# Every fourth slot of a fused attention and two-layer kernel does both chunks of the first projection as rounded products

**Profiler page.** The page is one execution under the profiler, slowest core; times in us unless marked ns, Lnnn a source line. Parts: engine busy times, 40 slices in busy tenths (PEclk is TensorE's granted clock), DMA queues, the critical chain, the costliest instruction groups (busy, mean ns, idle before and its releaser), DMA issues.

```text
span 1194.7 us, 16181 instructions
## 1 busy us (share of the span) xinstructions
PE 1180.0 (99%) x4621; PEld 806.0 (67%) x4621; DVE 1060.4 (89%) x1130; ACT 1081.1 (90%) x1325; POOL 656.8 (55%) x497
## 2 busy tenths in 40 slices
PE   8899999999999999999999999999999999999998
PEld 3776666666666666666666666666666666666665
DVE  3799999999999999999999999999999999999940
ACT  4599999999999999999999999999999999999963
POOL 0121566556656655665665665566466566656565
PEclk9989999999999999999999999999999999999999
DMA  9830344344343443433434434444344343344330
GB/s 373 309 96 9 96 103 99 92 108 100 91 104 94 98 101 96 107 89 100 99 95 103 99 95 103 97 100 95 96 105 96 93 107 91 99 102 101 95 83 16
DMA packets 65347, 126.51 MB, mean 106 GB/s; under 512 B 7400, under 2 KB 61480, under 8 KB 63400
## 3 DMA queue, kind: packets, MB, share of 16 engines
q0 software_dynamic: 28224, 48.18, 23.8%
q1 hardware_dynamic: 37096, 78.00, 17.2%
HBM read 23.42 MB, written 6.39 MB: 25 GB/s over the span
## 4 chain that ended last, share of the span: by engine, by line
PE 93%; DVE 2%; ACT 2%; DMA 2%; issue 1%; SPq 0%; DVEq 0%
PE acc L583 28%; PE acc L520 14%; PE hid L556 8%; PE hid L555 8%; PE hid L557 7%; PE hid L501 7%; PE hid L502 7%; PE acc L526 4%; PE acc L524 4%; PE acc L523 4%; DMA work<-kT 1%; PE hid L396 1%; DVE work L843 1%; DVE work L857 1%; DMA work<-v 1%
## 5 line engine op out<-in xcount | busy, mean ns | idle before, releaser
L919 POOL TENSOR_TENSOR work<-work 128x960 f32<-128x960 f32 x208 | 370.9, 1783 | 291.1 <-DVE g_neg L836 154.5
L583 PE MATMUL acc<-work,wout_sb 128*128 128x480 f32 x832 | 368.4, 566 | 0.1
L875 DVE SCALAR_TENSOR_TENSOR work<-work,coef 128x960 f32<-128x960 f32 x208 | 252.5, 1214 | 18.8 <-ACT work L696 18.8
L843 DVE TENSOR_TENSOR work<-work,hid 128x960 f32<-128x960 f32 x208 | 238.9, 1148 | 33.9 <-ACT work L666 31.0
L857 DVE SCALAR_TENSOR_TENSOR work<-work,coef_den 128x960 f32<-128x960 f32 x208 | 260.3, 1251 | 0.0
L848 DVE SCALAR_TENSOR_TENSOR work<-work,coef,hid 128x960 f32<-128x960 f32 x208 | 252.3, 1213 | 6.5
L693 ACT ACTIVATE work<-hid 128x960 f32<-128x960 f32 x208 | 205.4, 987 | 44.8 <-PE hid L557 44.7
L936 POOL DMA_DIRECT2D g_lo<-g_neg x196 | 171.9, 877 | 129.8 <-DMA g_lo<-work 113.0
L583 PEld LDWEIGHTS acc<-work,wout_sb 128*128 128x128 f32 x832 | 157.0, 189 | 102.6 <-issue 89.5
L501 PE MATMUL hid<-q_att,aw_hi 113*128 113x480 f32 x416 | 224.4, 539 | 1.8 <-DVE work L848 1.7
L666 ACT ACTIVATE work<-hid,coef 128x960 f32<-128x960 f32 x208 | 225.2, 1082 | 0.0
(11 more groups left out here) (109 smaller groups left out, 1166.2 us busy)
## 6 DMA issues: line engine op xcount, KB each, us to landing
g_lo<-work SPq DMA_DIRECT2D x196, 240.0 KB, 2.2
g_lo<-g_neg POOLq DMA_DIRECT2D x196, 240.0 KB, 3.3
outT<-y_out SPq DMA_DIRECT2D x26, 240.0 KB, 2.0
work<-v SPq DMA_DIRECT2D x6, 1024.0 KB, 7.8
work<-qT SPq DMA_DIRECT2D x12, 480.0 KB, 3.8
work<-kT SPq DMA_DIRECT2D x5, 1024.0 KB, 7.2
w_in_sb<-w_in SPq DMA_DIRECT2D x2, 1024.0 KB, 10.9
wout_sb<-w_out SPq DMA_DIRECT2D x2, 1024.0 KB, 11.2
```

The source lines that it names most:

```text
L583: mm = nc.tensor.matmul(acc2[:, 0:TILE], wout2_sb[:, 2 * po + c, :], rbuf[:, (j - LAG_OUT2) % R_BUFS, c, :], start=(po == 0 and c == 0), s ...
L843: nc.vector.tensor_tensor(u, u, h, ALU.mult).then_inc(v_ready, 1)
L875: nc.vector.scalar_tensor_tensor(out=u, in0=u, scalar=A0, in1=q, op0=ALU.add, op1=ALU.mult).then_inc(g_ready, 1)
L919: nc.gpsimd.tensor_tensor(r, r, r, ALU.mult).then_inc(sq_ready, 1)
```

**Old kernel.**

- median of 3 runs: 1198.93 us
- profiled execution, its own time: 1196.5 us
- its span in the profile: 1194.7 us
- PE (TensorE products) busy: 1180.0 us, 99%
- DVE (VectorE) busy: 1060.4 us, 89%
- ACT (ScalarE) busy: 1081.1 us, 90%
- POOL (GpSimd) busy: 656.8 us, 55%
- mean granted TensorE clock: 0.996

**Task.**

```python
def sm(a, b):
    s = (1/sqrt(128)) * (a @ b.T); s = s - s.max(-1); e = exp(s)
    return e / (e.sum(-1) + 1e-9)
x = sm(q, agents) @ (sm(agents, k) @ v)          # 12480 tokens, 128 wide, 49 agents

h = x @ w_in1                                    # 128 -> 2048
g = (a0 + a1*h + a2*h^2 + a3*h^3) / (1 + |b0|*|h| + |b1|*h^2 + 1e-6)
x = g @ w_out1                                   # 2048 -> 128, the first projection

h = x @ w_in2                                    # 128 -> 2048
out = (s * max(h, 0)^2 + b) @ w_out2
```

**Change tried.** The plain stretch of the first projection grows from 12 to 20 slots. From slot 28 on, each slot whose buffer is number 0 (every fourth) does its even chunk as three rounded products too. For it the negation, the copy and the accumulating transfer are twice as wide in these slots, and the even chunks' weights are split in slots 7 to 9. To make room, x1 and y_out move into w_in1_sb, which is no longer read then.

```diff
-PLAIN = 12
+PLAIN = 20
+BOTH = (0,)
+SINGLES = [b for b in range(G_BUFS) if b not in BOTH]
+PAIR_FROM = 28
+EVEN_SPLIT_SLOT = 7
...
+        even_hi = sb("even_hi", [128, PAIRS // G_BUFS, len(BOTH), D], F32R)
+        even_neg_hi, even_neg_lo: the same
+        pair_neg = sb("pair_neg", [128, len(BOTH), 2, TILE], F32R)
+        pair_lo = sb("pair_lo", [128, len(BOTH), 2, TILE], F32R)
-        g_neg = sb("g_neg", [128, G_BUFS, TILE], F32R)
-        g_lo = sb("g_lo", [128, G_BUFS, TILE], F32R)
+        g_neg = sb("g_neg", [128, len(SINGLES), 1, TILE], F32R)
+        g_lo = sb("g_lo", [128, len(SINGLES), 1, TILE], F32R)
...
-        x1 = sb("x1", [D, TILE])
+        x1 = w_in1_sb[:, 0:TILE]
-        y_out = sb("y_out", [D, 2, TILE])
+        y_out = w_in1_sb[:, TILE:3 * TILE].rearrange("p (r n) -> p r n", r=2)
...
+        def split_of(first, j, lag):
+            gb = (j - lag) % G_BUFS
+            if gb not in BOTH:
+                return g_neg[:, SINGLES.index(gb)], g_lo[:, SINGLES.index(gb)], 1
+            c0 = 0 if first - lag >= PAIR_FROM else 1
+            return pair_neg[:, BOTH.index(gb), c0:2], pair_lo[:, BOTH.index(gb), c0:2], c0
...   # sync engine: the copy
-                    sp.dma_start(g_lo[:, gb, :].bitcast(F32), ubuf[:, (j - LAG_NEG) % U_BUFS, 1, :]).then_inc(g_copied[gb], 16)
+                    sp.dma_start(low.bitcast(F32), ubuf[:, (j - LAG_NEG) % U_BUFS, c0:2, :]).then_inc(g_copied[gb], 16)
...   # TensorE: the first projection
-                    nc.tensor.matmul(x, wout1_sb[:, 2 * po, :], u[:, 0, :], start=(po == 0), stop=False)
+                    neg, low, c0 = split_of(first, j, LAG_OUT1)
+                    if c0 == 1 or not is_split(first, LAG_OUT1):
+                        nc.tensor.matmul(x, wout1_sb[:, 2 * po, :], u[:, 0, :], start=(po == 0), stop=False)
                     if is_split(first, LAG_OUT1):
+                        c1 = 1 - c0
                         pe.wait_ge(*neg_made(tile, j, LAG_OUT1))
-                        nc.tensor.matmul(x, wout1_neg_hi[:, po, :], g_neg[:, gb, :], start=False, stop=False)
-                        nc.tensor.matmul(x, wout1_neg_lo[:, po, :], g_neg[:, gb, :], start=False, stop=False)
+                        if c0 == 0:
+                            block, side = po // G_BUFS, BOTH.index(gb)
+                            nc.tensor.matmul(x, even_neg_hi[:, block, side, :], neg[:, 0, :], start=(po == 0), stop=False)
+                            nc.tensor.matmul(x, even_neg_lo[:, block, side, :], neg[:, 0, :], start=False, stop=False)
+                        nc.tensor.matmul(x, wout1_neg_hi[:, po, :], neg[:, c1, :], start=False, stop=False)
+                        nc.tensor.matmul(x, wout1_neg_lo[:, po, :], neg[:, c1, :], start=False, stop=False)
                         pe.wait_ge(glo_ready[gb], ring_count(tile, j, LAG_OUT1))
-                        nc.tensor.matmul(x, wout1_hi[:, po, :], g_lo[:, gb, :],
+                        if c0 == 0:
+                            nc.tensor.matmul(x, even_hi[:, block, side, :], low[:, 0, :], start=False, stop=False)
+                        nc.tensor.matmul(x, wout1_hi[:, po, :], low[:, c1, :],
                                          start=False, stop=(po == PAIRS - 1)).then_inc(out1_done, 1)
...   # VectorE (ScalarE alike): the negation
-                    nc.vector.tensor_scalar(g_neg[:, gb, :], ubuf[:, (j - LAG_NEG) % U_BUFS, 1, :], -1.0, None,
+                    nc.vector.tensor_scalar(neg, ubuf[:, (j - LAG_NEG) % U_BUFS, c0:2, :], -1.0, None,
...   # GpSimd: the accumulating transfer
-                    nc.gpsimd.dma_start(g_lo[:, gb, :].bitcast(F32), g_neg[:, gb, :].bitcast(F32),
+                    nc.gpsimd.dma_start(low.bitcast(F32), neg.bitcast(F32),
                                         accum_op=ALU.add).then_inc(glo_ready[gb], 16)
```

More of the change, by code:

```diff
@@ L150, in build @@
         wout1_neg_lo = sb("wout1_neg_lo", [128, PAIRS, D], F32R)
-        g_neg = sb("g_neg", [128, G_BUFS, TILE], F32R)
-        g_lo = sb("g_lo", [128, G_BUFS, TILE], F32R)
+        even_hi = sb("even_hi", [128, PAIRS // G_BUFS, len(BOTH), D], F32R)
+        even_neg_hi = sb("even_neg_hi", [128, PAIRS // G_BUFS, len(BOTH), D], F32R)
+        even_neg_lo = sb("even_neg_lo", [128, PAIRS // G_BUFS, len(BOTH), D], F32R)
+        pair_neg = sb("pair_neg", [128, len(BOTH), 2, TILE], F32R)
+        pair_lo = sb("pair_lo", [128, len(BOTH), 2, TILE], F32R)
+        g_neg = sb("g_neg", [128, len(SINGLES), 1, TILE], F32R)
+        g_lo = sb("g_lo", [128, len(SINGLES), 1, TILE], F32R)
         wout2_sb = sb("wout2_sb", [128, CHUNKS, D])
@@ L223, in build @@
         glo_ready = [sem(f"glo_ready{i}") for i in range(G_BUFS)]
+        even_hi_ready, even_neg_hi_ready, even_neg_lo_ready = sem("even_hi_ready"), sem("even_neg_hi_ready"), sem("even_neg_lo_ready")
         wout1_hi_ready, wout1_neg_hi_ready, wout1_neg_lo_ready = sem("wout1_hi_ready"), sem("wout1_neg_hi_ready"), sem("wout1_neg_lo_ready")
@@ L260, in build @@
         wout1_odd = wout1_sb[:].rearrange("p (o two) d -> p o two d", two=2)[:, :, 1, :]
+        wout1_even = wout1_sb[:].rearrange("p (o s two) d -> p o s two d", s=G_BUFS, two=2)[:, :, BOTH[0]:BOTH[-1] + 1, 0, :]
+        def split_of(first, j, lag):
[4 more added lines that the diff above has]
+            return pair_neg[:, BOTH.index(gb), c0:2], pair_lo[:, BOTH.index(gb), c0:2], c0
         def ring_count(tile, j, lag):
@@ L359, in slot @@
                     gb = (j - LAG_NEG) % G_BUFS
+                    neg, low, c0 = split_of(first, j, LAG_NEG)
                     product = counted(at(1 - LAG_NEG))
@@ L516, in slot @@
                         pe.wait_ge(wout1_neg_lo_ready, 1)
+                        pe.wait_ge(even_hi_ready, 1)
+                        pe.wait_ge(even_neg_hi_ready, 1)
+                        pe.wait_ge(even_neg_lo_ready, 1)
                     if po == 0 and first - LAG_OUT1 >= PAIRS:
@@ L672, in slot @@
                     act.wait_ge(out1_done, at(1 - LAG_OUT1))
+                    if first < BODY:
+                        act.wait_ge(aw_ready, 4)
                     if first >= LAG_OUT1 + PAIRS:
                         act.wait_ge(x1_lo_ready, tile(LAG_OUT1, 0))
-                    nc.scalar.activation(x1[:], acc1[:, 0:TILE], ACT.Copy).then_inc(x1_ready, 1)
+                    nc.scalar.activation(x1, acc1[:, 0:TILE], ACT.Copy).then_inc(x1_ready, 1)
                     nc.scalar.activation(x1_hi[:, par, :], acc1[:, 0:TILE], ACT.Copy).then_inc(x1_hi_ready, 1)
@@ L682, in slot @@
                         act.wait_ge(out1_done, at(1 - LAG_NEG - G_BUFS))
-                    nc.scalar.activation(g_neg[:, (j - LAG_NEG) % G_BUFS, :], ubuf[:, (j - LAG_NEG) % U_BUFS, 1, :], ACT.Copy,
+                    neg, low, c0 = split_of(first, j, LAG_NEG)
+                    nc.scalar.activation(neg, ubuf[:, (j - LAG_NEG) % U_BUFS, c0:2, :], ACT.Copy,
                                          scale=-1.0).then_inc(gneg_ready[1], 1)
@@ L706, in slot @@
                     nc.scalar.activation(wout1_hi[:], wout1_odd, ACT.Copy).then_inc(wout1_hi_ready, 1)
+                if first == EVEN_SPLIT_SLOT:
+                    nc.scalar.activation(even_hi[:], wout1_even, ACT.Copy).then_inc(even_hi_ready, 1)
+                if first == EVEN_SPLIT_SLOT + 2:
+                    act.wait_ge(even_hi_ready, 1)
+                    nc.scalar.activation(even_neg_hi[:], even_hi[:].bitcast(F32), ACT.Copy, scale=-1.0).then_inc(even_neg_hi_ready, 1)
                 if first == W1_SPLIT_SLOT + 2:
@@ L929, in slot @@
                     nc.gpsimd.tensor_tensor(wout1_neg_lo[:], wout1_hi[:].bitcast(F32), wout1_odd, ALU.subtract).then_inc(wout1_neg_lo_ready, 1)
+                if first == EVEN_SPLIT_SLOT + 1:
+                    pool.wait_ge(even_hi_ready, 1)
+                    pool.wait_ge(u_ready, at(1))
+                    nc.gpsimd.tensor_tensor(even_neg_lo[:], even_hi[:].bitcast(F32), wout1_even, ALU.subtract).then_inc(even_neg_lo_ready, 1)
                 if is_split(first, LAG_NEG):
                     gb = (j - LAG_NEG) % G_BUFS
+                    neg, low, c0 = split_of(first, j, LAG_NEG)
                     pool.wait_ge(*neg_made(tile, j, LAG_NEG))
@@ L945, in slot @@
                     pool.wait_ge(x1_hi_ready, tile(LAG_OUT1, 1))
-                    nc.gpsimd.tensor_tensor(x1_lo[:, par, :], x1[:], x1_hi[:, par, :].bitcast(F32), ALU.subtract).then_inc(x1_lo_ready, 1)
+                    nc.gpsimd.tensor_tensor(x1_lo[:, par, :], x1, x1_hi[:, par, :].bitcast(F32), ALU.subtract).then_inc(x1_lo_ready, 1)
             run_slots(pool, slot)
```

**Forecast.** The prediction took TensorE (PE) to bound the kernel: 6.7 us gained in 45 paired slots, 1.2 us given back by eight plain slots, net 5.5 us, 1193.4 us. With small waits it predicted 1193.6 us, range 1190 to 1202.

**Outcome.** Run time stayed within half a per cent, down by 0.18%.

The changed kernel takes 1196.63 us by median (16 runs), against 1198.26 us for the kernel before in the runs beside it: a ratio of 0.9982, 95% interval 0.9976 to 0.9989. The ratio is that of the means; by it the kernel is 2.1 us faster (0.0018 x 1198), while the two medians lie 1.6 us apart. Every "us under before" further on goes by the ratio. The forecast was 5.3 us faster. The profiled execution took 1193.8 us, against 1196.5 before.

A forecast was written before the change was run, and what follows sets the result against it.

The forecast's parts named there:

- What bounds the kernel: In the steady stretch TensorE never rests, 200.00 of 200 us, against 189.29 for VectorE and 190.22 for ScalarE.
- What one paired slot gains: In slots 28, 32 ... 204, three rounded products for one fp32 product gain about 0.15 us each, 6.7 us in 45.
- Eight more plain slots: On TensorE, the longer plain stretch gives 8 x 0.15 = 1.2 us back.
- The hope that VectorE's lighter work there would give some of it back: The first slots may lose less than 1.2 us, as VectorE has less to negate there; no size given.
- VectorE's load: The 0.41 us negation doubles once in four slots, about 4 us in 200; VectorE reaches some 193 of 198.5.
- PE's lead over the others to shrink once, about 1 us, and little waiting after that: Paired slots: doubled transfers turn 2.7 us of slack before TensorE's reader into none; about 1 us lost once.
- The way to the other side: Double transfers land late in every paired slot: 0.3 us wait in 45, 13.5 us against 5.5, 1207 us; slower 0.17.

**Why the prediction was right in direction and too large.**

The kernel became 0.18% faster, 2.1 us by the ratio where 5.3 were forecast. The time lies in the range (1190 to 1202), but the case given most, faster by over 0.3% (0.62), did not come; within 0.3% had been given 0.21. The gain of the products was right, and the waits behind the wider transfers were put too low. Below, the kernel's 208 slots (one for each pair of chunks) are counted on TensorE, and a slot is late when TensorE takes longer over it than is usual at its place.

**What bounds the kernel.** The prediction said that TensorE does, in the steady stretch. Right: it was busy for 199.75 of 200 us, and for 200.00 with the wide transfers made narrow, with VectorE at 192.

**What one paired slot gains.** It said 0.805 - 0.66, about 0.15 us for a plain fp32 product exchanged for three rounded ones, 6.7 us in 45 slots. Right, and a little low: with narrow transfers and so without waits, slots 24 to 206 went from 971.25 us to 963.31, which is 7.9 us in the 44 products that fall there, 0.18 each.

**Eight more plain slots.** It said 1.2 us. In the traces they cost 1.18 us, and 1.20 where the plain stretch was made longer alone (timed at a ratio of 1.0002, 0.9993 to 1.0011, which can't tell 1.2 us from nothing). The hope that VectorE's lighter work there would give some of it back wasn't borne out: the eight slots took 1.2 us more in full, and where the stretch was made longer alone, the 16 slots ahead of them took 75.27 us against 75.23.

**VectorE's load.** It said that the negation doubles to some 0.8 us and VectorE stays under TensorE. It took 0.66 us, and VectorE reached 192.27 of 200 us; this was not the loss.

**The transfers: here the prediction failed.** The step was "PE's lead over the others to shrink once, about 1 us, and little waiting after that". That step put little or nothing on the waits that follow, and they took 3.1 us in the trace of the change. It did size the usual 480 KB transfer, somewhat too high (2.8 us for the copy where 3.2 follow from its growth by 1 us, 4.4 us for the accumulation against the 4.8 to 5.3 assumed). The 2.7 us between the landing of a buffer and its first reader on TensorE shrank to 0.7 by median for a wide buffer, and not to none, and in most tiles nobody waits. What it didn't see is that the slack was there for unusual transfers. GpSimd issues three of its transfers 1.0 to 1.9 us after all that they wait for, where 0.57 us is usual, in the kernel before as well as in every variant, and a copy lands late now and then (by 1.8 us in the trace before). With 240 KB transfers none of it shows. A 480 KB accumulation makes the copy behind it land in 3.1 to 3.7 us in most cases, in place of 2.2. So GpSimd's next issue comes 1.2 us ahead of VectorE's negation of that tile, where it came 2.1 us ahead before. A further delay of 0.4 to 0.8 us, by a late issue in two tiles and by a copy of 3.51 us in the third, then does up to two things. The reader on TensorE waits for the transfer (0.4 us). And VectorE's negation, which had slipped in between two GpSimd instructions, is caught behind both: 2.1 to 2.4 us in place of 0.60, and TensorE is late by 0.7 us two slots on. The lead of about 1 us that was to be lost once shows nowhere by itself: the slots from 207 to the end took 0.9 us more in this trace, and they vary by 1.1 us over the traces.

**The main cause of the missing 3 us is the width of the two transfers.** With the change kept but both transfers of a paired slot narrowed to 240 KB (the even chunk's low part left out of the sum), the kernel took 1192.2 us (0.9952 of before), against 1196.6 (0.9982) for the change: 3.6 us by the ratios, 3.7 us by slots 24 to 206 of the traces, and 5.8 us under before. That this is close to the 5.3 forecast is partly luck, as the products gained 7.9 us where 6.7 were forecast. Of the 3.7 us in the slots 3.1 are late slots. With GpSimd's subtraction ordered behind VectorE's negation the kernel took 1194.8 us (0.9973), 1.1 us of the 3.6, though with intervals that overlap; in the traces the late slots fell from 3.1 to 1.4 us. With all the preparation but no rounded even product it took 1200.8 us (1.0027), and TensorE was late in the same three tiles, by 2.1 us. So the waits come from the preparation, and the order of the two engines accounts for about half of them; the rest is mostly the reader on TensorE waiting for the late transfer.

**The way to the other side.** It was put as 0.3 us of wait in each of 45 paired slots. In the trace the waits fall on three tiles of 26, 0.8 to 1.2 us each.

**What stays open.** The variant with wide transfers and only 12 plain slots had 5.6 us of late slots in its trace and took 1197.1 us, while with narrow transfers and 12 plain slots it took 1189.6. That the loss is the wide transfers' is shown. Two of the nine late slots of that trace read buffers whose copies landed in 5.6 and 5.2 us; why more of the rare delays reach TensorE there is not shown. Nor was it tried which of the two wide transfers does it, the copy or the accumulation, or what makes GpSimd issue those three transfers late. And the trace of the change is its fastest execution, 2.8 us under the median: what the usual execution waits for was not seen.

**What to carry to other kernels.**

When a change spends slack, size it against the latest arrival in the trace and not against the median: a buffer that lies ready 2.7 us ahead of its reader by median may be what hides a delay of 0.7 to 1.3 us beyond the usual, three times per run. And where two engines share a resource, see in which gap one of them runs today, and by how much the other would have to slip to close it; here 0.4 us more delay turned a negation of 0.6 us into one of 2.1. Cutting both traces at the same slots and subtracting shows within a few hundredths of a microsecond which slots lost time, where shares of busy time (99% before, 99% after) show nothing.

**What the runs showed of the hardware.**

- A GpSimd-issued transfer can start late with nothing seen to wait for. Transfers 60, 113 and 117 of the kernel came 1.0 to 1.3, 1.91 and 1.29 us after all that they wait for in all eight traces, where the median is 0.57 us, at the same count though at other times and slots (the chunks of slot 72 or 80 for the first, as the plain stretch is 12 or 20).
- From 240 to 480 KB within on-chip memory, the plain copy grew from 2.2 to 2.8 us and the accumulating one from 3.3 to 4.4 us; a 240 KB copy issued while the 480 KB accumulation was under way took 3.35 us by median in the trace of the change (3.1 to 3.7 in most cases, 4.1 at most), and 2.2 us beside a 240 KB accumulation.
- VectorE's negation took 0.41 us for 480 columns and 0.66 us for 960.
- In all eight traces, where the 480-column negation met GpSimd's multiplication (L939) or subtraction (L993), it ended 0.25 to 0.29 us after one of them ended: after the multiplication it was 0.60 us long (0.9 to 1.25 in three cases), after a subtraction met alone 1.3 to 1.7 us, and after both 1.9 to 2.4 us.
